# Attention, mixture of experts and maxout block: half-expert weights in a ring of five slots, issued one matrix at a time

## The edit

The weights lie in five slots (`SLOTS`) of half an expert (w1 or w2), each with a high and a low part, and the last block's weights follow the experts' through the same ring as three more matrices (`HALVES` is 19), split by GpSimd like the rest. To make room, `xt` holds 8 tiles (`XR`); tiles 8 to 24 are gathered into `passing` (where slot 4 lies) and `last_row`, written in sorted order to DRAM (`xs`) by SyncE, and loaded again by ScalarE, each six tiles ahead of its use. GpSimd subtracts a whole matrix and then issues the next. `xc` and its copy are gone, and the loops of the expert stage are unrolled.

```diff
@@ SBUF @@
-            w = m("w", [P, 2, 4, KD * FF], F32R)
-            xc = m("xc", [P, D])
-        xt = keep("xt", [P, TILES, D])
+                passing = a("passing", [P, 2 * XR, D])
+            w = m("w", [P, SLOTS, 2, HC], F32R)
+            xt = m("xt", [P, XR, D])
@@ sync @@
-            def stage_raw(j, expert, k, c, first):
...
+            def stage_raw(m, c, expert=None):
+                q = m * WC + c
+                if q >= NS:
+                    sp.wait_ge(w_low, q - NS + 1)
+                if m >= 2 * E:
+                    src = wx[m - 2 * E, :, c * PC:(c + 1) * PC]
...
+                sp.dma_start(stage[:, q % NS, :], src).then_inc(stage_in[q % NS], 16)
...
-            for c in range(WC):
-                stage_raw(1, 1, 1, c, False)
+            def pass_on(first, last, tiles):
+                for t in range(max(first, last - 4), last):
+                    sp.wait_ge(passed_in[t % 4], 16 * ((t - XR) // 4 + 1))
+                sp.dma_start(xs[first * P:last * P, :].rearrange("(t p) n -> p t n", p=P), tiles
+                             ).then_inc(sorted_in, 16)
+
+            for c in range(NS):
+                stage_raw(3, c, 1)
+            pass_on(XR, 2 * XR, passing[:, 0:XR, :])
+            for c in range(NS, WC):
+                stage_raw(3, c, 1)
+            pass_on(2 * XR, 3 * XR, passing[:, XR:2 * XR, :])
+            pass_on(3 * XR, TILES, last_row[:, :, :])
...
+            for n in range(2 * E, HALVES):
+                for c in range(WC):
+                    stage_raw(n, c)
@@ gpsimd @@
+            def weight_high(m, expert=None):
+                if m >= SLOTS:
+                    earlier, k = divmod(m - SLOTS, 2)
+                    tiles = pool.value_load(table[0:1, DONE + earlier:DONE + earlier + 1], min_val=1,
+                                            max_val=TILES + 1)
+                    pool.wait_ge((w1_used, w2_used)[k], tiles)
...
             def gather_tile(t):
+                if t < XR:
+                    into, arrived = xt[:, t, :], xt_in[t]
+                else:
+                    into = passing[:, t - XR, :] if t < 3 * XR else last_row[:, 0, :]
+                    arrived = passed_in[t % 4]
...
+            gather_tiles(0, XR)
             pool.wait_ge(table_set, 1)
             pool.wait_ge(source_set, 2)
-            weight_high(1, 1, 1, 1, False)
-            gather_tiles(TA, 2 * TA)
+            weight_high(3, 1)
+            gather_tiles(XR, 2 * XR)
             for c in range(WC):
-                weight_low(1, 1, 1, c)
-            gather_tiles(2 * TA, TILES)
...
-            def advance(j, slot):
-                expert = order_expert(j)
-                weight_high(j, expert, slot, 0, True)
-                for c in range(WC):
-                    weight_low(j - 1, 1 - slot, 1, c)
-                weight_high(j, expert, slot, 1, True)
-                for c in range(WC):
-                    weight_low(j, slot, 0, c)
...
+                weight_low(3, c)
+            gather_tiles(2 * XR, TILES)
             expert = order_expert(2)
+            pool.wait_ge(sorted_in, 48)
+            weight_high(4, expert)
+            for n in range(5, HALVES + 1):
+                for c in range(WC):
+                    weight_low(n - 1, c)
+                if n < 2 * E:
+                    if n % 2 == 0:
+                        expert = order_expert(n // 2)
+                    weight_high(n, expert)
+                elif n < HALVES:
+                    weight_high(n)
@@ tensor @@
-                pe.wait_ge(xc_set, t + 1)
+                if t < XR:
+                    pe.wait_ge(xt_in[t], 16)
+                else:
+                    pe.wait_ge(xs_in[t % XR], 16 * (t // XR))
...
-                pe.wait_ge(w1_split, order * WC + WC)
+                pe.wait_ge(w_low, order * (2 * WC) + WC)
...
-                    pe.wait_ge(wsplit_lo, fm + 1)
+                    pe.wait_ge(w_low, (2 * E + fm // 2) * WC + 3 * (fm % 2) + 3)
@@ scalar @@
+            def load_tile(t):
+                act.wait_ge(xt_turned, t - XR + 1)
+                act.wait_ge(sorted_in, 48)
+                act.dma_start(xt[:, t % XR, :], xs[t * P:(t + 1) * P, :]).then_inc(xs_in[t % XR], 16)
...
+            for t in range(TILES):
+                relu(t, t == 0)
+                if t + 1 < TILES:
+                    x_high(t + 1, False)
+                h_high(t, t == 0)
...
+                else:
+                    store_tile(t - 1)
+                    if XR <= t + AHEAD + 3 < TILES:
+                        load_tile(t + AHEAD + 3)
-            act.dma_start(w_raw[:, :, :, :, :], w123).then_inc(wraw_in, 16)
-            act.dma_start(wo_raw[:, :, :], w_out.rearrange("(f p) n -> p f n", p=P)).then_inc(woraw_in, 16)
-            def w_high(fm):
-                nc.scalar.copy(wh[:, fm], w_raw[:, fm]).then_inc(wsplit_hi, 1)
@@ vector @@
-                nc.vector.tensor_copy(xc[:, :], xt[:, ds(t, 1), :].rearrange("p t n -> p (t n)")).then_inc(xc_set, 1)
-                nc.vector.tensor_tensor(wl[:, fm], w_raw[:, fm], wh[:, fm], ALU.subtract).then_inc(wsplit_lo, 1)
```

More of the change, by code:

```diff
@@ L38, in strided, with program @@
     return bass.AP(start.tensor, start.offset, [start.ap[0]] + [list(d) for d in dims])
-def program(nc, kx, qx, v, w_bd, emb_bd, tau, w1, w2, w123, w_out, xd, ys, out):
+def program(nc, kx, qx, v, w_bd, emb_bd, tau, w1, w2, wx, xd, xs, ys, out):
     UNITS, THIRDS, _, TT = kx.shape
@@ L74, in program @@
     QR = 3
-    XG = 8
+    XR = 8
+    SLOTS = 5
+    HC = KD * FF
+    HALVES = 2 * E + FM // 2
+    AHEAD = 3
+    UC = KD * 3 * P
+    assert TILES == 3 * XR + 1
     assert HD == 64 and FT == P and CH == 9 and D == 512 and FF == 1024 and E == 8
@@ L95, in program @@
         ORDER, EXPERT, DONE = 0, 32, 40
[L98 to L118, removed]
-        xt = keep("xt", [P, TILES, D])
-        W_PLACES = FM * KD * 3 * P // D
+        last_row = keep("last_row", [P, 1, D])
+        lgz = keep("lgz", [P, T, E])
+        soft = keep("soft", [P, T, E])
+        gs = keep("gs", [P, 6, T])
         with ExitStack() as ctx_m:
@@ L169, in program @@
                 wbh = a("wbh", [P, 2 * FT], F32R)
+                qr = a("qr", [P, QR, KD, P])
+                cen = a("cen", [P, 2, 4, FT])
+                wbl = a("wbl", [P, 2 * FT], F32R)
+                one_f = a("one_f", [P, P])
+                kts = a("kts", [P, 2, 2, FT])
+                kvs = a("kvs", [P, UNITS, 2, 2, 2 * VE])
+                kp = a("kp", [P, 3, 2, 4, FT])
+                qp = kp
             with ExitStack() as ctx:
                 a = sbuf_in(ctx)
[L172 to L176, removed]
-            w = m("w", [P, 2, 4, KD * FF], F32R)
-            W1H, W1L, W2H, W2L = range(4)
-            xc = m("xc", [P, D])
+                a("slots_0_to_2_again", [P, 6, HC])
+                row_b = a("row_b", [P, T, P], BF16)
+            with ExitStack() as ctx:
+                f = sbuf_in(ctx)
+                f("slots_0_to_3", [P, 8, HC])
+                yg = f("yg", [P, G3, D])
+                yh = f("yh", [P, 2, KD, GT], F32R)
+                yl = f("yl", [P, 2, KD, GT], F32R)
+                fh = f("fh", [P, FM, GT], F32R)
+                fl = f("fl", [P, FM, GT], F32R)
+                m1 = f("m1", [P, GT])
+                m2 = f("m2", [P, 2, GT])
+                m3 = f("m3", [P, 2, GT])
+                os_ = f("os_", [P, 2, D])
+            with ExitStack() as ctx:
+                a = sbuf_in(ctx)
+                a("slots_0_to_3_again", [P, 8, HC])
+                passing = a("passing", [P, 2 * XR, D])
+            w = m("w", [P, SLOTS, 2, HC], F32R)
+            HI, LO = range(2)
+            xt = m("xt", [P, XR, D])
             xh = m("xh", [P, KD, P], F32R)
@@ L185, in program, with half, up_weight, out_weight @@
             yo = m("yo", [P, D])
[L186 to L199, removed]
+        def half(n):
+            return n % SLOTS
+        def up_weight(level, fm, k, j):
+            at = fm % 2 * UC + (k * 3 + j) * P
+            return w[:, half(2 * E + fm // 2), level, at:at + P]
+        def out_weight(level, fm):
+            at = 2 * UC + fm % 2 * D
+            return w[:, half(2 * E + fm // 2), level, at:at + D]
         with ExitStack() as ctx:
@@ L254, in program @@
         stage_in = [sem(f"stage_in{i}") for i in range(NS)]
[L255 to L260, removed]
+        hi_in = [[sem(f"hi_in{i}{k}") for k in range(2)] for i in range(2)]
+        xt_in = [sem(f"xt_in{i}") for i in range(XR)]
+        passed_in = [sem(f"passed_in{i}") for i in range(4)]
+        sorted_in = sem("sorted_in")
+        xs_in = [sem(f"xs_in{i}") for i in range(XR)]
+        w_low, w1_used, w2_used = (sem(n) for n in ("w_low", "w1_used", "w2_used"))
+        xt_turned, x_hi, x_lo, hid_done, hid_relu, hid_turned, h_hi, h_lo, y_out, ys_in = (
+            sem(n) for n in ("xt_turned", "x_hi", "x_lo", "hid_done", "hid_relu", "hid_turned", "h_hi",
```

(167 more changed lines are left out.)

113 lines of the change are left out of this document (33 added, 80 removed).

## What the kernel has to compute

```python
x = attention(q, k, v, w_phi)                       # linear attention, (2304, 512)
logits = normalised(x) @ normalised(emb).T / tau    # 8 experts
e = argmax(logits); gate = softmax(logits)[e]
y = gate * (relu(x @ w1[e]) @ w2[e])                # w1 512x1024, w2 1024x512 of the token's expert
h = max(y @ m1, y @ m2, y @ m3)                     # 512x768 each
out = h @ w_out                                     # 768x512
```

## Where the time went without the edit

| | us |
|---|---|
| median of 3 runs | 902.67 |
| the profiled execution's own time | 901.89 |
| its span in the profile | 900.3 |
| TensorE busy | 839.2 (93%) |
| VectorE busy | 345.9 (38%) |
| ScalarE busy | 262.9 (29%) |
| GpSimd busy | 286.9 (32%) |
| mean granted clock of TensorE | 0.97 of full |

### One profiled run, no edit

One profiled execution on the slowest core, in us unless ns is written; L12 is line 12 of the kernel. 1 busy time (PEld: TensorE's weight loads), 2 busy tenths in 40 slices (PEclk: granted clock), 3 DMA queues, 4 the chain that ended last, 5 costly groups with the idle time before them and its releaser, 6 DMA issues.

```text
span 900.3 us, 15155 instructions
## 1 busy us (share of the span) xinstructions
PE 839.2 (93%) x5141; PEld 767.0 (85%) x5142; DVE 345.9 (38%) x681; ACT 262.9 (29%) x502; POOL 286.9 (32%) x274
## 2 busy tenths in 40 slices
PE   7999999997599985899999999489999999999998
PEld 6999999997488864788888788389999999999997
DVE  5544567888444250223342311435122322313121
ACT  6665555654122210121221212223111111112111
POOL 4453324441375567863563600211000010100000
PEclk9999999999699996999999999889999999999999
DMA  4753625542475879993778602200101011000000
GB/s 135 237 161 89 179 91 173 183 135 84 122 245 175 278 258 302 287 304 123 264 259 312 209 13 94 67 27 24 47 24 47 12 36 35 22 36 0 36 1 35
DMA packets 63211, 116.24 MB, mean 129 GB/s; under 512 B 8192, under 2 KB 20736, under 8 KB 63040
## 3 DMA queue, kind: packets, MB, share of 16 engines
q1 hardware_dynamic: 42256, 57.85, 19.9%
q0 software_dynamic: 16384, 44.96, 15.8%
q10 hardware_dynamic: 4528, 12.85, 3.9%
HBM read 99.65 MB, written 15.99 MB: 128 GB/s over the span
## 4 chain that ended last, share of the span: by engine, by line
PE 84%; DMA 6%; DVE 4%; POOL 3%; issue 2%; SPq 0%; ACT 0%; POOLq 0%; DVEq 0%
PE up L788 8%; PE up L789 8%; PE up L790 8%; PE kv L584 6%; PE nd L636 6%; PE hp L716 5%; PE hp L718 4%; PE hp L717 4%; PE yp L741 4%; PE yp L743 4%; PE yp L742 4%; DMA stage<-w 4%; POOL w L415 2%; PE pj L559 2%; PE op L806 2%
## 5 line engine op out<-in xcount | busy, mean ns | idle before, releaser
L415 POOL TENSOR_TENSOR w<-stage,w 128x512 fp32r<-128x512 f32 x128 | 161.7, 1289 | 99.5 <-DMA stage<-w 94.8
L788 PE MATMUL up<-yh,wh 128*128 128x384 f32 x432 | 146.3, 339 | 1.4 <-DVE yl L1320 1.4
L790 PE MATMUL up<-yh,wl 128*128 128x384 f32 x432 | 145.2, 336 | 0.0
L789 PE MATMUL up<-yl,wh 128*128 128x384 f32 x432 | 145.1, 336 | 0.0
L534 POOL DMA_INDIRECT yg<-ys,pos x18 | 25.4, 1411 | 247.3 <-PE yt L773 184.0
L716 PE MATMUL hp<-w,xh 128*128 x200 | 82.5, 412 | 20.8 <-POOL w L415 18.7
L788 PEld LDWEIGHTS up<-yh,wh 128*128 128x128 f32 x432 | 81.8, 189 | 2.0 <-DVE yl L1320 1.8
L1332 DVE TENSOR_TENSOR m<-up,m 128x384 f32<-128x384 f32 x36 | 20.1, 557 | 164.4 <-PE up L790 164.4
L741 PE MATMUL yp<-w,hh 128*128 x200 | 80.4, 402 | 1.9 <-DVE hl L1274 1.9
L789 PEld LDWEIGHTS up<-yl,wh 128*128 128x128 f32 x432 | 81.8, 189 | 0.2
L790 PEld LDWEIGHTS up<-yh,wl 128*128 128x128 f32 x432 | 81.7, 189 | 0.0
(11 more groups left out here) (192 smaller groups left out, 1507.1 us busy)
## 6 DMA issues: line engine op xcount, KB each, us to landing
w<-w POOLq DMA_DIRECT2D x32, 1024.0 KB, 7.7
stage<-w SPq DMA_DIRECT2D x128, 256.0 KB, 3.3
ys<-yo ACTq DMA_DIRECT2D x25, 256.0 KB, 3.7
kr<-kx SPq DMA_DIRECT2D x24, 192.0 KB, 3.2
vs<-v SPq DMA_DIRECT2D x24, 192.0 KB, 2.6
qr<-qx SPq DMA_DIRECT2D x18, 256.0 KB, 2.9
xd<-xo SPq DMA_DIRECT2D x18, 256.0 KB, 2.0
w_raw<-w ACTq DMA_DIRECT2D x1, 4608.0 KB, 17.7
```

Source lines behind the costliest of these rows:

```text
L415: nc.gpsimd.tensor_tensor(w[:, slot, 2 * k + 1, cols], stage[:, c % NS, :], w[:, slot, 2 * k, cols], ALU.subtract).then_inc((w1_split, w2_ ...
L788: nc.tensor.matmul(into, wh[:, fm, k, j, :], yh[:, odd, k, :], start=k == 0, stop=False)
L789: nc.tensor.matmul(into, wh[:, fm, k, j, :], yl[:, odd, k, :], start=False, stop=False)
L790: last = nc.tensor.matmul(into, wl[:, fm, k, j, :], yh[:, odd, k, :], start=False, stop=k == KD - 1)
```

## Expected

The weights' chain behind the DRAM writes bounds it: matrix 4 near 304 plus five 16 us periods puts the fifth expert at 384 to 385, 7 us late; about 3 returned, 4 slower: 906 us, 80% range 895 to 914.

## Timing with the edit

New time over old: 1.0163, so slower.

The changed kernel takes 918.68 us (median of 4 runs, 914.92 to 921.64), against 902.70 for the kernel before on the same chip (4 runs, 902.13 to 907.64): a ratio of 1.0163, 95% interval 1.0123 to 1.0203. It is 16 us slower by the medians. In a later set of rounds the unaltered changed kernel took 917.56 us against 903.43 (ratio 1.0154, 1.0108 to 1.0199). Executions of one kernel differ by several us (the kernel before ran between 900.75 and 911.76 in the 17 runs of the later rounds), so a median of a few runs is uncertain by a few us; the profiled executions of the two kernels, of 901.89 and 914.92 us, are 13 us apart, and a second profiled execution of the changed kernel, of 918.15 us, is 16 above that of the kernel before.

The account below looks back on a forecast made before the run.

Parts of the forecast that it names:

- Late start of the chain: GpSimd's weights: the first DRAM write delays matrix 3's subtraction to near 280 (from 272.9); matrix 4 issues near 304, not 291.22.
- Some 16 us a half expert: Expert stage, GpSimd: serial issue, data wait and subtraction take some 16 us a matrix, so five periods after matrix 4's issue.
- Serial issue by itself is cheap: Expert stage, GpSimd: issuing after the subtraction costs little, some 16 us a half expert against tile work of 19.
- comparison with the 19 us of TensorE's work for each matrix: Expert stage: tile work of 25 x 12.3 / 16 = 19 us per half expert exceeds the serial chain's some 16.
- ScalarE's wait for the writes at tile 2: ScalarE waits for the DRAM writes; tile 3's hidden layer slips from 283.62 to about 305, TensorE's fifth expert to 384.
- About 3 us given back: Less low clock, no collision with the 4.6 MB load at tile 20, no first-group splitting on ScalarE and VectorE: about 3 us.
- The strongest way to the other side: Writes overlap the gathers and land near 293; the fifth expert starts near 373 and the kernel takes 896 us.

## Review

### Why the prediction missed

The prediction was 906 us, range 895 to 914; the time is 918.68. It said slower, and the change is slower; the size is wrong by a factor of four or so (4 against 16 us).

The main cause of the slowdown is that tiles 8 to 24 are written out to DRAM. Call the weights' matrices by number, two to an expert from 0. GpSimd may issue matrix 4 (w1 of the third expert) only when the writes have landed, since the tiles lie where that matrix goes, and this chain of weights, with no slack up to there, decides when TensorE gets the fifth expert. Without the three writes and the waits for them, all else left serial, matrix 4 was issued at 289.93 us instead of 301.58, and the kernel took 904.47 us against 917.56 for the changed one in the same rounds and 903.43 for the one before.

The fifth expert begins 14.2 us late (392.06 against 377.88). Of this 10.4 us are the later issue of matrix 4 (301.58 against 291.22). The other 3.9 are the five matrices from there on, up to the end of the fifth expert's w1: 90.3 us against 86.4.

- **Late start of the chain: right.** The prediction had the first write hold back the staging of matrix 3 until about 280 and matrix 4 issued near 304. Measured: matrix 3 done at 279.3, matrix 4 issued at 301.58. With the staging chunks issued ahead of the write GpSimd's stop of 6.7 us inside matrix 3 vanished.
- **"Some 16 us a half expert": the step that failed.** This term of the sum says how long GpSimd takes from the issue of one matrix to that of the next; it was taken from the one serial matrix of the kernel before, which waited 4.07 us for its data. With five of them at 80 us the new chain would have been 6.4 us faster than the old one; it was 3.9 slower. The five serial matrices of the changed kernel waited 6.38, 6.23, 6.04, 7.49 and 5.49 us, and some stood up to half a us more for staging chunks, 18.05 us a matrix. The old one was the first after a pause. Such a first one is quicker in other runs too: without the writes it waited 4.31 us and the next four 6.29 to 6.93. In the changed kernel the first waited 6.38 as well, so the pause is not all of it. That the waits grow by sharing the DMA engines with the staging, the tile stores and the new tile reloads is likely, but was not tested. Five times 2 us are 10 us at the fifth expert. With 18.05 in place of 16 the same sum gives 304 + 90 = 394, 16 us late, less the 3 us to be given back: 13 us, a time of 916. Even without the writes to DRAM the serial period was 17.8.
- **"Serial issue by itself is cheap": only in part.** Issuing a matrix ahead of the subtraction alone took the period from 18.05 to 16.8 us, the fifth expert from 392.06 to 385.75 and the time to 913.17 us, 0.7 to 0.8% below the changed kernel. So up to the fifth expert, where the chain is late, the order costs about 6 us. The prediction's comparison with the 19 us of TensorE's work for each matrix held behind it, where TensorE waits for no weights. Serial issue is not the main cause: without the writes the serial kernel is level with the kernel before, whose chain waited 10.5 us for free slots in the same stretch. Why the period did not fall to the 14.7 us of the kernel before was not isolated; the DMA engines moved 322 GB/s in that stretch.
- **ScalarE's wait for the writes at tile 2: right, and beside the path.** The prediction put the turn of tile 3's hidden layer at about 305 and TensorE at the fifth expert at 384 by itself. Measured: 302.04 and, taking off the 10.6 us that it stood there for weights, about 381.5. With ScalarE's wait moved to later tiles, TensorE stood 35.0 us for weights instead of 11.6 and the kernel still took 915.88 us.
- **About 3 us given back: 1.3 measured**, 14.2 us late at the fifth expert and 12.9 at the last block. The first group of the last block gained nothing from having no weights to split: its first up matmul is 12.93 us late (602.61 against 589.68), and so is a turn behind it (617.32 against 604.39).
- **From 13 to 16 us.** The profiled executions of the two kernels (901.89 and 914.92 us) are 13 us apart, the medians 16. In a second profiled execution of the changed kernel, of 918.15 us, matrix 4 was issued at 301.68, but the period was 18.4 us and the fifth expert began at 393.98, 16.1 late. What makes the period vary is not known.
- **The strongest way to the other side**, writes that overlap the gathers and have landed near 293, did not come: the second write is issued at 292.88, after the gathers of its tiles.
- The range was too narrow for a sum in which one term, taken from a single row, counts five times.

### What to carry to other kernels

When buffers are shared between two uses, ask what has to drain before the second use can begin, and what else stands in the same DMA queue: here a few small loads behind a 2 MB write made their reader stand 6.7 us, and the wait for the last write 10.6, where 5.4 were left without the writes. A period that is multiplied should be read from a stretch with the same neighbours on the DMA engines; a single transfer after a pause can flatter it (4.31 us of wait against 6.29 to 6.93 for those behind it). A wait of TensorE that goes away gives nothing where a slower chain beside it ends later: the 18.6 us that TensorE stood behind ScalarE went, and its wait for weights grew by 23.4.

### What was not expected of the hardware

One profiled execution, that of the kernel with the staging chunks first, started slowly. In it the matmuls of 128x65 between 12 and 22 us took 414 ns on average, against 271 in the changed kernel's profile. The lines of that stretch follow, first the changed kernel's, then the slow start's (count | busy us, mean ns):

```profile
L600 PE MATMUL kv<-vs,kp 128*128 128x65 f32 x58 | 7.1, 271 | 0.0
```

```profile
L600 PE MATMUL kv<-vs,kp 128*128 128x65 f32 x29 | 6.5, 414 | 0.0
```

Half as many ran in the same time, while the granted clock reads 1.00 in both. The weight loads beside them took 333 ns (median) against 192. Elsewhere in the changed kernel's profile 330 ns go with a granted clock of 0.50 (304 to 306 us) and 190 with 1.00. So the matrix engine may have run at the lower of its two levels (1.2 and not 2.4 GHz) in the slow start without the record showing it; this is inferred and not shown. By 25 us both ran at the same pace, and all that follows came 5 to 6 us later: the first gather came at 236.21 against 230.81. What holds TensorE back there was not tested, and the two profiled executions of the changed kernel itself do not have it.
